# Softmax between two products: two halves that are turned and split apart, low scores in the same PSUM sum, norms of q spread by a product with ones

## What was changed

The low terms of the split scores are added to the same PSUM sum as the high ones. The squares' last chunk is added straight into the final sum, and the reduction over two tiles becomes an addition. A matrix of ones times the sum of q's squares gives q's squared norms on all partitions, so that root, 1e-6 and reciprocal work on 128 x 256 elements in place of four columns, and the diagonal matrix and its product go. The softmax is worked by halves of its rows: exponential, turn, high and low part of one, then of the other, and the second turn lies inside the first W block. The first half of w_in is loaded ahead of v, three of its eight pieces are split ahead of the roots and a fourth behind them. v's first sums move from VectorE to GpSimd. There are fewer fillers.

```diff
-EARLY = 2
-
-WARM_START, WARM_NORM, WARM_SOFTMAX, WARM_TURN = 6, 4, 12, 6
+EARLY = 3
+
+WARM_START, WARM_SOFTMAX, WARM_TURN = 6, 8, 3
...
-        SCORE, LOW, NORM, WARM = 4, 0, 2, 7
-        ET = (3, 2)
+        SCORE, NORM, WARM = 4, 2, 7
+        ET = (3, 0)
...
+            load_w_in(0)
             load_v(0)
-            load_w_in(0)
             load_w_in(1)
...
+            for which in range(4):
+                v_sums_(0, which)
             for group in MADE[1:HG + 4]:
                 slot_sums_(group)
...
-            act.wait_ge(split_used, SPLIT)
-            for c in range(CB):
-                nc.scalar.activation(s_low[:, c, :], ps[:, LOW + c, 0:C], ACT.Copy).then_inc(low_copied, 1)
-            v_hi_(0, 0)
-            act.wait_ge(norm_mm, 1)
-            nc.scalar.activation(norm[:, :], ps[:, NORM, 0:2 * CB], ACT.Sqrt).then_inc(norm_root, 1)
-            nc.scalar.activation(unread[:, 1:2], ones[:, 0:1], ACT.Exp)
             for n in range(EARLY):
                 split_w_in(n)
-            for c in range(CB):
+            act.wait_ge(norm_mm, 1)
+            nc.scalar.activation(rq[:, :], ps[:, NORM, 0:C], ACT.Sqrt).then_inc(norm_root, 1)
+            nc.scalar.activation(norm_k[:, :], ps[:, NORM, C:C + CB], ACT.Sqrt).then_inc(norm_root, 1)
+            nc.scalar.activation(unread[:, 1:2], ones[:, 0:1], ACT.Exp)
+            split_w_in(EARLY)
+
+            def exp(c):
                 act.wait_ge(att_step, RK + 2 + 2 * c)
                 nc.scalar.activation(e[:, c, :], e[:, c, :], ACT.Exp, bias=negmax[:, c:c + 1],
                                      accum_out=esum[:, c:c + 1]).then_inc(e_done, 1)
-            v_hi_(0, 1)
-            for d in range(CB):
-                act.wait_ge(eT_mm, d + 1)
-                nc.scalar.activation(eT_hi[:, d, :], ps[:, ET[d], 0:C], ACT.Copy).then_inc(eT_hi_done, 1)
-            split_w_in(2)
-            split_w_in(3)
+
+            def eT_high(c):
+                act.wait_ge(eT_mm, c + 1)
+                nc.scalar.activation(eT_hi[:, :, c * P:(c + 1) * P],
+                                     ps[:, ET[c], 0:C].rearrange("p (d c) -> p d c", d=CB),
+                                     ACT.Copy).then_inc(eT_hi_done, 1)
+
+            exp(0)
+            eT_high(0)
+            exp(1)
+            eT_high(1)
+            split_w_in(4)
+            split_w_in(5)
             act.wait_ge(att_step, E_SCALE)
             W_copy(0)
-            split_w_in(4)
-            split_w_in(5)
+            v_hi_(0, 0)
             W_copy(1)
+            v_hi_(0, 1)
+            W_copy(2)
             v_hi_(0, 2)
-            W_copy(2)
             slot_hi_(("h", 0, 0))
+            W_copy(3)
             v_hi_(0, 3)
             split_w_in(6)
-            W_copy(3)
+            W_copy(4)
             split_w_in(7)
-            W_copy(4)
...
-            for slot in range(KQ_SLOTS):
-                add(ROUNDS - 1, slot, CHUNK if slot < KQ_SLOTS - 1 else NT - (CHUNKS - 1) * CHUNK)
-            dve.wait_ge(summed, CHUNKS)
-            nc.vector.tensor_reduce(asum[:, :], sq_sum.rearrange("p t c -> p c t"), AX_X,
-                                    ALU.add).then_inc(norm_sum, 1)
-
...
-            for which in range(3):
-                v_sums_(which)
+            dve.wait_ge(summed, CHUNKS)
+            nc.vector.tensor_tensor(asum[:, :], sq_sum[:, 0, :], asum[:, :], ALU.add).then_inc(norm_sum, 1)
             dve.wait_ge(tau_in, 16)
             nc.vector.reciprocal(rtau[:, 0:1], tau_c[:, 0:1]).then_inc(att_step, 1)
+            w_in_lo_(0)
+            w_in_lo_(1)
             dve.wait_ge(norm_root, 1)
-            nc.vector.tensor_scalar(norm[:, :], norm[:, :], 1e-6, None, ALU.add).then_inc(att_step, 1)
-            dve.wait_ge(att_step, 2)
-            nc.vector.reciprocal(norm[:, :], norm[:, :]).then_inc(att_step, 1)
-            dve.wait_ge(att_step, 3)
-            for d in range(CB):
-                nc.vector.tensor_scalar(diag[:, d, :], ident[:, :], norm[:, CB + d:CB + d + 1], None,
-                                        ALU.mult).then_inc(att_step, 1)
-            nc.vector.tensor_scalar(rk[:, :], norm[:, 0:CB], rtau[:, 0:1], None, ALU.mult).then_inc(att_step, 1)
-            dve.wait_ge(low_copied, CB)
+            nc.vector.tensor_scalar(rq[:, :], rq[:, :], 1e-6, None, ALU.add).then_inc(att_step, 1)
+            dve.wait_ge(norm_root, 2)
+            nc.vector.tensor_scalar(norm_k[:, :], norm_k[:, :], 1e-6, None, ALU.add).then_inc(att_step, 1)
+            dve.wait_ge(att_step, GUARDED)
+            nc.vector.reciprocal(rq[:, :], rq[:, :]).then_inc(att_step, 1)
+            nc.vector.reciprocal(norm_k[:, :], norm_k[:, :]).then_inc(att_step, 1)
+            dve.wait_ge(att_step, RECIPROCAL)
+            nc.vector.tensor_scalar(rk[:, :], norm_k[:, :], rtau[:, 0:1], None, ALU.mult).then_inc(att_step, 1)
+            w_in_lo_(2)
             dve.wait_ge(whole_used, 2 * WHOLE)
-            for c in range(CB):
-                nc.vector.tensor_tensor(e[:, c, :], ps[:, SCORE + c, 0:C], s_low[:, c, :], ALU.add).then_inc(added, 1)
-            dve.wait_ge(rq_mm, 1)
-            dve.wait_ge(added, CB)
+            dve.wait_ge(split_used, SPLIT)
             dve.wait_ge(att_step, RK)
             for c in range(CB):
-                nc.vector.scalar_tensor_tensor(e[:, c, :], e[:, c, :], rk[:, c:c + 1], ps[:, NORM, 0:C],
+                nc.vector.scalar_tensor_tensor(e[:, c, :], ps[:, SCORE + c, 0:C], rk[:, c:c + 1], rq[:, :],
                                                ALU.mult, ALU.mult).then_inc(att_step, 1)
                 dve.wait_ge(att_step, RK + 1 + 2 * c)
                 nc.vector.tensor_reduce(negmax[:, c:c + 1], e[:, c, :], AX_X, ALU.max, negate=True).then_inc(att_step, 1)
-            v_sums_(3)
-            for n in range(EARLY):
-                w_in_lo_(n)
-            for d in range(CB):
-                dve.wait_ge(eT_hi_done, d + 1)
-                nc.vector.tensor_tensor(eT_lo[:, d, :], ps[:, ET[d], 0:C], eT_hi[:, d, :].bitcast(F32),
-                                        ALU.subtract).then_inc(eT_done, 1)
+            w_in_lo_(3)
+
+            def eT_low(c):
+                dve.wait_ge(eT_hi_done, c + 1)
+                cols = slice(c * P, (c + 1) * P)
+                nc.vector.tensor_tensor(eT_lo[:, :, cols], ps[:, ET[c], 0:C].rearrange("p (d c) -> p d c", d=CB),
+                                        eT_hi[:, :, cols].bitcast(F32), ALU.subtract).then_inc(eT_done, 1)
+
+            eT_low(0)
             dve.wait_ge(e_done, CB)
             nc.vector.tensor_scalar(rsum[:, :], esum[:, :], 1e-9, None, ALU.add).then_inc(att_step, 1)
+            eT_low(1)
             dve.wait_ge(att_step, E_SCALE - 1)
             nc.vector.reciprocal(rsum[:, :], rsum[:, :]).then_inc(att_step, 1)
-            w_in_lo_(2)
-            w_in_lo_(3)
-            v_lo(0)
-            v_lo(1)
             w_in_lo_(4)
             w_in_lo_(5)
+            v_lo(0)
             first_slot_sums()
+            v_lo(1)
+            slot_lo_(("h", 0, 0))
...
-                            nc.tensor.matmul(ps[:, SCORE + c, 0:C], k_hi, q_hi, start=False, stop=False)
-                            nc.tensor.matmul(ps[:, LOW + c, 0:C], k_hi, q_lo, start=first and t == 0, stop=False)
-                            mm = nc.tensor.matmul(ps[:, LOW + c, 0:C], k_lo, q_hi, start=False,
-                                                  stop=last and t == n - 1)
+                            score = ps[:, SCORE + c, 0:C]
+                            nc.tensor.matmul(score, k_hi, q_hi, start=False, stop=False)
+                            nc.tensor.matmul(score, k_hi, q_lo, start=False, stop=False)
+                            mm = nc.tensor.matmul(score, k_lo, q_hi, start=False, stop=False)
...
             scores(0, 0, first=True)
             scores(0, 2)
-            scores(0, 1, first=True)
+            scores(0, 1)
...
-            scores(ROUNDS - 1, 3, last=True)
             pe.wait_ge(norm_sum, 1)
-            for d in range(CB):
-                nc.tensor.matmul(ps[:, NORM, CB + d:CB + d + 1], asum[:, C + d * P:C + (d + 1) * P],
-                                 ones[:, 0:1], start=True, stop=True)
+            nc.tensor.matmul(ps[:, NORM, 0:C], ones[:, :], asum[:, C:2 * C], start=True, stop=True)
             for c in range(CB):
-                mm = nc.tensor.matmul(ps[:, NORM, c:c + 1], asum[:, c * P:(c + 1) * P], ones[:, 0:1],
+                mm = nc.tensor.matmul(ps[:, NORM, C + c:C + c + 1], asum[:, c * P:(c + 1) * P], ones[:, 0:1],
                                       start=True, stop=True)
             mm.then_inc(norm_mm, 1)
+            scores(ROUNDS - 1, 3)
             scores(ROUNDS - 1, 5, NT - (CHUNKS - 1) * CHUNK, last=True)
-            keep_warm(WARM, WARM_NORM)
-
-            pe.wait_ge(att_step, 3 + CB)
-            for d in range(CB):
-                mm = nc.tensor.matmul(ps[:, NORM, d * P:(d + 1) * P], ones[:, :], diag[:, d, :], start=True, stop=True)
```

(74 more changed lines are left out.)

## The program it belongs to

```python
qn = q / (norm(q, axis=1) + 1e-6)               # q, k, v: (1, N, C); norms over the tokens
kn = k / (norm(k, axis=1) + 1e-6)
s = kn.transpose(0, 2, 1) @ qn / tau            # (1, C, C)
s = s - s.max(-1)
a = exp(s)
a /= a.sum(-1) + 1e-9
x = (v @ a).reshape(N, C)
h = x @ moe_w_in                                # C x 2048
x = maximum(0.01 * h, h) @ moe_w_out            # 2048 x C
gate = 1 / (1 + exp(-(x @ moe2_w_gate)))        # C x 1536
val = x @ moe2_w_val
return (gate * val) @ moe2_w_out                # 1536 x C
```

## Baseline

| | before |
|---|---|
| time, median of 3 runs | 1104.45 us (1104.0 to 1105.34) |
| profiled execution: its time, its span | 1106.27 us, 1104.5 us |
| granted TensorE clock, mean | 0.998 of full speed |
| PE, DVE, ACT, POOL busy in the span | 98%, 75%, 52%, 14% |
| chain that ended last: PE, DVE, ACT | 85%, 8%, 3% |
| DVE and ACT busy, 52 to 56 us | 3.73 and 2.80 of 4.00 us |
| DVE and ACT busy, 56 to 60 us | 3.55 and 3.90 of 4.00 us |
| DVE and ACT busy, 64 to 72 us | 7.75 and 6.97 of 8.00 us |

### Its profile

One profiled execution on the slowest core, in us unless ns is written; L12 is line 12 of the kernel. 1 busy time (PEld: TensorE's weight loads), 2 busy tenths in 40 slices (PEclk: granted clock), 3 DMA queues, 4 the chain that ended last, 5 costly groups with the idle time before them and its releaser, 6 DMA issues.

```text
span 1104.5 us, 13877 instructions
## 1 busy us (share of the span) xinstructions
PE 1086.1 (98%) x4888; PEld 901.4 (82%) x4888; DVE 827.7 (75%) x1251; ACT 577.3 (52%) x995; POOL 151.8 (14%) x166
## 2 busy tenths in 40 slices
PE   9999989999999999999999999999999999999998
PEld 8978767878877888887888887788887788898897
DVE  6898779986668776668887567877666877766776
ACT  8887655545554445454444455444555444545433
POOL 6341314510002110002110001110000111000000
PEclk9999999999999999999999999999999999999999
DMA  8723633444223334233333423332422333422430
GB/s 320 271 99 145 234 124 129 152 177 139 101 105 134 129 106 137 100 130 109 110 125 101 138 100 125 114 134 101 138 100 101 134 134 110 143 107 79 155 113 34
DMA packets 30437, 144.55 MB, mean 131 GB/s; under 512 B 3232, under 2 KB 4256, under 8 KB 30368
## 3 DMA queue, kind: packets, MB, share of 16 engines
q1 hardware_dynamic: 30368, 143.67, 37.5%
HBM read 119.14 MB, written 24.51 MB: 130 GB/s over the span
## 4 chain that ended last, share of the span: by engine, by line
PE 85%; DVE 8%; ACT 3%; issue 2%; DMA 1%; POOL 0%; DVEq 0%; SPq 0%; ACTq 0%
PE ps L1093 27%; PE ps L1094 27%; PE ps L1095 27%; PE ps L1119 2%; DVE u L862 1%; DVE u L856 1%; DVE gp L912 1%; DVE second L907 1%; DVE blocks L874 1%; DVE ring L930 1%; ACT gp L590 1%; ACT blocks L596 1%; DVE blocks L868 1%; ACT ring L652 1%; ACT s L559 1%
## 5 line engine op out<-in xcount | busy, mean ns | idle before, releaser
L1093 PE MATMUL ps<-yx,ring 128*128 128x512 f32 (+1 forms) x504 | 197.9, 393 | 6.0 <-DVE u L862 4.6
L1094 PE MATMUL ps<-yx,ring 128*128 128x512 f32 (+1 forms) x504 | 194.5, 386 | 0.0
L1095 PE MATMUL ps<-yx,ring 128*128 128x512 f32 (+1 forms) x504 | 194.4, 386 | 0.0
L895 DVE TENSOR_TENSOR gp<-blocks,gp 128x512 fp32r<-128x512 f32 (+1 forms) x192 | 130.5, 680 | 72.5 <-ACT blocks L596 70.9
L614 ACT ACTIVATE gp<-second 128x512 fp32r<-128x512 f32 (+1 forms) x144 | 89.1, 624 | 139.6 <-DVE second L907 138.5
L590 ACT ACTIVATE gp<-blocks 128x512 fp32r<-128x512 f32 (+1 forms) x144 | 89.0, 618 | 130.3 <-DVE blocks L868 113.3
L1093 PE MATMUL ps<-gp,wo_hi 128*128 128x512 f32 (+1 forms) x384 | 149.4, 389 | 3.1 <-DVE gp L895 2.9
L1094 PE MATMUL ps<-gp,wo_lo 128*128 128x512 f32 (+1 forms) x384 | 148.6, 387 | 0.0
L1095 PE MATMUL ps<-gp,wo_hi 128*128 128x512 f32 (+1 forms) x384 | 148.6, 387 | 0.0
L856 DVE TENSOR_TENSOR u<-ps,s 128x512 f32<-128x512 f32 (+1 forms) x120 | 81.3, 677 | 84.8 <-PE ps L1095 76.5
L1093 PE MATMUL ps<-vx,ring 128*128 128x512 f32 (+1 forms) x336 | 130.7, 389 | 2.8 <-DVE ring L930 1.8
(11 more groups left out here) (130 smaller groups left out, 1742.5 us busy)
## 6 DMA issues: line engine op xcount, KB each, us to landing
ring<-weight_slots SPq DMA_DIRECT2D x100, 896.0 KB, 4.6
weight_slots<-ring SPq DMA_DIRECT2D x20, 896.0 KB, 4.6
kq<-in_kq_dram SPq DMA_DIRECT2D x23, 512.0 KB, 5.4
v_raw<-in_v_dram SPq DMA_DIRECT2D x10, 512.0 KB, 4.8
out_dram<-second SPq DMA_DIRECT2D x5, 1024.0 KB, 8.9
piece<-in_w_out_dram SPq DMA_DIRECT2D x14, 256.0 KB, 3.1
w_in_raw<-in_w_in_dram SPq DMA_DIRECT2D x2, 1024.0 KB, 10.5
raw_gate<-in_w_gv_dram SPq DMA_DIRECT2D x6, 256.0 KB, 4.4
```

The lines of the kernel that those rows point to most:

```text
L895: nc.vector.tensor_tensor(g_block(group, b, 1), block_tile(group, b), g_block(group, b, 0).bitcast(F32), ALU.subtract).then_inc(g_split, 1)
L1093: nc.tensor.matmul(acc, w_h, x_h, start=start, stop=False, skip_group_check=more)
L1094: nc.tensor.matmul(acc, w_l, x_h, start=False, stop=False, skip_group_check=more)
L1095: return nc.tensor.matmul(acc, w_h, x_l, start=False, stop=stop, skip_group_check=more)
```

## Measured

The kernel needs nearly the same time, 0.29% more.

The changed kernel took 1108.1 us (1105.9 to 1110.69), the kernel before 1104.82 us (1104.0 to 1105.65): a ratio of 1.0029, 95% interval 1.002 to 1.0038. It is slower, by 3.3 us. The profiled execution took 1109.63 us with a span of 1107.8 us.

The account below looks back on a forecast made before the run. A serial VectorE and ScalarE chain was taken to set the pace. Scaling a microsecond late, product at 51.2 us, first copy up to 0.5 us late, VectorE's load earlier: net 0.6 us off, 1103.8 us, range 1102.0 to 1105.2.

Parts of the forecast that it names:

- The reciprocal's size: Before the scaling: q's reciprocal over 256 columns, some 7 ns for an element, estimated to add 1.8 us.
- earlier sums: Ahead of the roots: two additions replace the 1.22 us reduction, so the squares are summed about 0.5 us earlier.
- the early product: Softmax times w_in: waits for one exponential, turn and split, not two; 2.9 of 4.2 us from scaling left.
- a lighter VectorE: After the scaling: VectorE sheds about 2.7 us, w_in's first remainders going ahead of it and v's sums to GpSimd.
- this net: Whole kernel: ScalarE's first copy up to 0.5 us late, VectorE's load about a microsecond earlier; net 0.6 us off.
- ScalarE's first copy of the product: After the product of softmax and w_in: was at 53.20 us, expected up to 0.5 us late.
- The scaling: Scaling of the scores, after the reciprocal: expected at 48.3 us, a microsecond later than the 47.26 us before.
- The root: Root of the norms on ScalarE, behind three w_in splits of 0.57 us each: expected done near 45.1 us.
- the small operations: Between root and scaling, beside addition, reciprocal and one remainder: expected to take 0.4 us.
- The strongest way to a slower end: Before the first turn: TensorE idles some 2 us, its clock falls, the product runs partly slower, 1107.5 us; slower 0.09.
- a reciprocal as quick as other operations of its width: Before the scaling: were q's reciprocal as quick as other 256-wide operations, 1.4 us more would go, to 1102.2 us.

## Review

### Why the prediction was wrong

**What happened.** The change makes the kernel 0.29% slower (1108.1 against 1104.82 us, ratio 1.0029, interval 1.002 to 1.0038), because the serial chain from the norms to the product of softmax and w_in became longer. The main cause is the reciprocal of q's norms on 128x256 elements, 1.75 us where 128x4 took 0.18. With it cut to four columns (the kernel then leaves the other columns without their reciprocal) the changed kernel took 1105.39 us, ratio 1.0004, interval 0.9994 to 1.0014: (1.0029 - 1.0004) x 1105 = 2.8 us of the 3.3. Added alone to the kernel before, with TensorE's clock in full there, it made that 1107.19 us, ratio 1.0016, with everything from the scaling to the first stored weight slot 1.8 us late.

Two things keep this from being the whole account. In the profiled executions the narrow reciprocal saved only 1.38 us between root and scaling (2.89 us instead of 4.27); what makes 2.8 us of it at the end is not shown, though the intervals, some 1.1 us to either side, leave room. And the wide reciprocal can be hidden up to the scaling: with the old order of w_in and v and the new arithmetic the scaling came 0.33 us ahead of before, and the kernel took 1106.61 us, ratio 1.0013.

**The reciprocal's size was right, its consequence was not.** The forecast priced it at 1.8 us from two small reciprocals that differ by 0.02 us, a thin base that held by some luck, and expected earlier sums, the early product and a lighter VectorE to make up for it. The step that failed is this net, put at 0.6 us to the good: ScalarE's first copy of the product was to be up to 0.5 us late and was 4.09 us late in the profiled execution (57.29 against 53.20 us). The sums of the squares, put 0.5 us earlier, ended at 43.19 us against 43.12 before. VectorE was lighter, but it waited: from 54 to 58 us it was busy 1.65 of 4.00 us (3.27 before) and idled 2.33 us for the second half.

**The scaling was forecast for 48.3 us and came at 50.63.** Two terms of that sum were mis-sized. The root was to be done near 45.1 us and was done at 46.72: ScalarE stood idle 2.18 us for w_in, which it had to split first, and began the root at 46.36. How early w_in lands varies: in another run, with more fillers on TensorE, ScalarE did not wait for it and the splits began at 43.19. And the small operations, put at 0.4 us, took 1.12 from the end of the reciprocal to the start of w_in's remainder (neighbours overlap a little), since one on 128x2 elements took 1.15 us beside GpSimd; with GpSimd's sums held back it took 0.23. That the sums went to GpSimd was counted as relief only.

**The early product was right, and did not count.** Of 4.2 us from scaling to product 2.9 were expected to be left; 3.23 were in the changed kernel at the low clock and 2.74 with the old order at the full one. But ScalarE and VectorE then wait for the second half, whose turn now stands behind the first product on TensorE. The time from the scaling to the end of the last low part was 4.24 us before (47.26 to 51.50) and 4.96 with the old order (46.93 to 51.89). That kernel had scaling, product and first copy all ahead of before and was still at 1.0013, so with the work done by halves the start of the chain, on which the forecast rested, does not set the end. With the roots ahead of w_in's splits the scaling came at 47.43 us with the clock in full, VectorE's remainders of w_in then stood ahead of the first low part, and the kernel took 1107.87 us.

**The strongest way to a slower end came true in its mechanism.** It said that TensorE would idle, its clock fall and the product run slowly, to 1107.5 us, and it had a chance of 0.09. TensorE idled 3.77 us and the granted clock was 0.50 from 52 to about 58 us. How much of the 3.3 us it costs is not settled. With 17 more fillers, the same start of the product and a full clock, the first slot's store came 1.62 us sooner; that kernel took 1107.3 us, but its fillers also held back the first turn by 2.6 us. In the changed kernel itself the four executions with the highest mean clock (0.998) took 1105.9 to 1107.64 us and the five with a lower one 1108.1 to 1110.69, so a late chain and a low clock come together there. That the clock is not needed for a loss is shown by the wide reciprocal in the kernel before (1.0016) and by the old order (1.0013), both with a clock of 1.00 in this stretch. The Trainium skill, "TensorE: Matmul & The Clock Gate", "Part 1: The HAM clock gate", has the array at 1.2 GHz when idle and 2.4 GHz when busy; the granted clock of 0.50 and 1.00 agrees with these two levels.

**A slip in a sum.** For a reciprocal as quick as other operations of its width the prediction took 1.4 us off 1103.8 and wrote 1102.2 us; it makes 1102.4. The case did not arise.

**What stays open.** The parts are not independent, and their differences do not add up to the whole. That GpSimd's sums cost time in the end (1106.61 us, 1.0017, when held back) is shown for the one operation, 0.92 us, but for the whole kernel the interval (1.0008 to 1.0025) overlaps the change's. How the loss divides between the late chain and the low clock is open, as said. Nor is the first slot's store a measure of the end: with GpSimd's sums held back it came 2.57 us late (61.56 against 58.99), and the first store of the output only 1.61 us late (259.87 against 258.26). In that execution TensorE's clock missed a later fall that all the other profiled executions have between 132 and 150 us. The gain of the low scores in the same sum was not tried by itself.

### What to carry to other kernels

Spreading a vector over all partitions by a product with ones took TensorE 0.70 us here, but what is then done on the spread form costs by its width: the reciprocal went from 0.18 to 1.75 us. The kernel before took root and reciprocal on four columns and spread them afterwards. On a serial chain that no later slack takes up, count for each operation what runs beside it on GpSimd and which transfer the engine's queue waits for first. Splitting a stage in halves made its first result early and its last one late here; it pays only if the engine that sets the pace wants the first.

### What the hardware showed

- The reciprocal took 1.75 us for 256 elements of a partition and 0.18 for 4, (1.75 - 0.18) / 252 = 6.2 ns for an element, while an addition on the same 128x256 took 0.29 us. The Trainium skill, "VectorE: DVE Perf Modes", "First, the fixed hardware budget", names a repeat count of 8 for it. At one cycle for a repeat and the 0.96 GHz that the Trainium skill, "SBUF — State Buffer", "SBUF: two separate sides", gives for VectorE's ports, the estimate is 2.1 us; the measured 1.75 us is less, and it decides.
- A 128x2 operation of VectorE began 0.15 us after one of GpSimd's sums and ended only when that did: it took 1.15 instead of 0.23 us. A sum of GpSimd took 1.63 instead of 1.26 us when VectorE's subtraction for w_in had begun first. The Trainium skill, "SBUF — State Buffer", "Who interferes with whom", calls this an exclusive lock of a shared port pair; these traces agree. Not every operation is caught: the wide reciprocal took 1.75 us both beside GpSimd's sum (1.26 us, not lengthened either) and without it, and scaling from PSUM took 0.47 us beside GpSimd too.
- The granted clock fell to 0.50 after TensorE had idled 3.77 us (the change), 3.03 us (GpSimd held back) and also 1.62 us (narrow reciprocal), but not after 1.40 us (wide reciprocal in the kernel before). The length of the gap alone does not decide: near 140 us the kernel before idled 2.62 us and its clock then fell to 0.50, while with GpSimd held back an idle time of 2.65 us ahead of the same product was followed by a clock of 1.00.
